# Transposes of the expert and last stages with operands read as fp32r

**Trace summary.** How to read it: one execution, slowest core, us unless ns; L and a number is a source line. 1 busy time by engine, 2 the same in 40 slices (tenths; PEclk the granted TensorE clock), 3 DMA queues, 4 the chain that set the end, 5 groups by cost and what they waited for, 6 DMA issues and landing times.

```text
span 1172.9 us, 19457 instructions
## 1 busy us (share of the span) xinstructions
PE 1120.0 (95%) x6316; PEld 979.7 (84%) x6317; DVE 410.6 (35%) x699; ACT 290.5 (25%) x651; POOL 484.5 (41%) x334
## 2 busy tenths in 40 slices
PE   7999259999999999999999998999999999999998
PEld 6899248888888888888888878999999999999997
DVE  5688542222222222222222234432332422423222
ACT  5788201211211211111111113221121211211211
POOL 6776054188957657483968229510010100100000
PEclk9899669999999999999999999999999999999999
DMA  8898358567533434242534223220020010200000
GB/s 273 261 287 280 101 165 261 172 211 244 180 116 92 132 96 126 86 134 65 157 100 137 89 72 99 73 81 1 1 81 0 19 61 0 80 0 0 27 1 27
DMA packets 61869, 128.74 MB, mean 110 GB/s; under 512 B 12272, under 2 KB 20464, under 8 KB 61840
## 3 DMA queue, kind: packets, MB, share of 16 engines
q0 software_dynamic: 18128, 64.42, 18.4%
q1 hardware_dynamic: 31472, 41.65, 10.7%
q10 hardware_dynamic: 12240, 22.29, 5.8%
HBM read 94.21 MB, written 34.11 MB: 109 GB/s over the span
## 4 chain that ended last, share of the span: by engine, by line
PE 93%; DVE 2%; DMA 2%; ACT 1%; POOL 1%; issue 1%; SPq 0%; ACTq 0%; DVEq 0%; POOLq 0%
PE bank L491 14%; PE bank L493 14%; PE bank L492 14%; PE bank L598 4%; PE bank L600 4%; PE bank L599 4%; PE wide L600 4%; PE wide L598 4%; PE wide L599 4%; PE wide L545 3%; PE wide L616 3%; PE wide L453 3%; PE wide L618 3%; PE wide L617 3%; PE bank L420 2%; PE bank L508 2%
## 5 line engine op out<-in xcount | busy, mean ns | idle before, releaser
L1018 POOL TENSOR_TENSOR wts<-stage,cfs 128x1024 fp32r<-128x1024 f32 x82 | 156.3, 1906 | 140.3 <-PE bank L493 130.0
L1020 POOL TENSOR_TENSOR wts<-stage,wts 128x1024 fp32r<-128x1024 f32 x82 | 196.7, 2399 | 6.4
L787 DVE TENSOR_TENSOR hid<-wide,hid 128x512 fp32r<-128x512 f32 x86 | 59.5, 692 | 266.2 <-ACT hid L919 266.2
L491 PE MATMUL bank<-wts,xin 128*128 x344 | 140.3, 408 | 2.9 <-DVE xin L781 2.9
L491 PE MATMUL bank<-wts,hid 128*128 x344 | 139.5, 406 | 0.4 <-issue 0.4
L919 ACT CAST hid<-wide 128x512 fp32r<-128x512 f32 x86 | 50.5, 587 | 348.0 <-PE wide L545 324.0
L1104 POOL DMA_INDIRECT rest<-ysort,posi x36 | 34.4, 955 | 247.5 <-PE bank L581 237.8
L493 PE MATMUL bank<-wts,xin 128*128 x344 | 136.6, 397 | 0.0
L492 PE MATMUL bank<-wts,xin 128*128 x344 | 136.5, 397 | 0.0
L493 PE MATMUL bank<-wts,hid 128*128 x344 | 135.9, 395 | 0.0
L492 PE MATMUL bank<-wts,hid 128*128 x344 | 135.8, 395 | 0.0
(11 more groups left out here) (122 smaller groups left out, 1884.3 us busy)
## 6 DMA issues: line engine op xcount, KB each, us to landing
stage<-wexp POOLq DMA_DIRECT2D x64, 512.0 KB, 4.1
xsort<-rest SPq DMA_DIRECT2D x43, 256.0 KB, 3.2
ysort<-rest ACTq DMA_DIRECT2D x43, 256.0 KB, 2.1
rest<-xsort ACTq DMA_DIRECT2D x42, 256.0 KB, 2.9
stage<-wffn POOLq DMA_DIRECT2D x18, 512.0 KB, 3.9
arena<-vt SPq DMA_DIRECT2D x24, 260.0 KB, 4.3
arena<-kt SPq DMA_DIRECT2D x24, 256.0 KB, 3.4
arena<-qt SPq DMA_DIRECT2D x24, 192.0 KB, 4.6
```

The costliest lines, as they stand in the source:

```text
L491: pe.matmul(dst, lhs[:, 0, c, :], w_hi_at, start=first, stop=False)
L787: nc.vector.tensor_tensor(hT[:, 1, cs, :], wide[0][:, half, :].rearrange("p (c i) -> p c i", c=4), hT[:, 0, cs, :].bitcast(F32), ALU.subtr ...
L1018: nc.gpsimd.tensor_tensor(hi, stage[u][:], cvec(K_ONE, 1).to_broadcast([P, CH]), ALU.mult).then_inc(w_hi, 1)
L1020: nc.gpsimd.tensor_tensor(lo, stage[u][:], hi.bitcast(F32), ALU.subtract).then_inc(w_lo, 1)
```

**Old kernel.**

| what | before |
|---|---|
| median of three runs | 1170.73 us (1170.62 to 1173.89) |
| profiled execution, time | 1174.69 us |
| profiled execution, span | 1172.9 us |
| TensorE matmul busy | 1120.0 us, 95% of the span |
| weight loads busy (they overlap matmuls) | 979.7 us, 84% |
| VectorE, ScalarE, GpSimd busy | 410.6, 290.5, 484.5 us |
| chain that ended last, TensorE's share | 93% |
| TensorE's granted clock, mean | 0.981 of full speed |

**Reference program.**

```python
def reference(**kwargs):
    ...
    attn_out = _attn_ref(**attn_kwargs)          # 4 x 8 heads x 576 x 64, window 32, dilation 1 or 4
    B, H, S, D = attn_out.shape
    x = np.ascontiguousarray(attn_out.transpose(0, 2, 1, 3)).reshape(B * S, H * D)
    x = _moe_ref(x=x, **moe_kwargs)
    return _moe2_ref(x=x, **moe2_kwargs)

def _moe_ref(x, w_gate, w_noise, noise, w1, w2):  # x 2304 x 512, 8 experts, hidden 1024
    ...
            h = np.maximum(x[mask] @ w1[e], 0.0)
            out[mask] += top2_w[mask, k, None] * (h @ w2[e])
    return out.astype(np.float32)

def _moe2_ref(x, w_gate, w_val, w_out):           # hidden 1536
    g = x @ w_gate
    silu = g * (1.0 / (1.0 + np.exp(-g)))
    val = x @ w_val
    return (silu * val @ w_out).astype(np.float32)
```

**Change tried.** A tile `rest_r` of type fp32r is laid over the same memory as `rest`, and the identity is copied once into an fp32r tile on VectorE. The transposes of `x`, of `h`, of the first gathered tile and of the last stage read the rows through `rest_r`, use the fp32r identity and write PSUM through an fp32r view. The bits of the rows are not rewritten. ScalarE and VectorE read PSUM as float32 as they did. The transposes of attention are unchanged.

```diff
+        ident_r = sb("ident_r", [P, P], F32R)
...
+        raw = ExitStack()
+        rest_r = raw.enter_context(nc.sbuf_tensor("rest_r", [P, REST], F32R))
+        raw.close()
         rest = sb("rest", [P, REST])
...
+        xg_r = rest_r[:, at[0]:at[0] + D]
         xg = later(D)
+        h_r = rest_r[:, at[0]:at[0] + F]
         h_sb = later(F)
...
+        ya_r = [rest_r[:, k * ROW:k * ROW + D] for k in range(GT)]
...
             def turn_x(t, first=False):
-                rows = xg
+                rows = xg_r
                 if first:
-                    rows = gath[0][:, 16:16 + D]
+                    rows = rest_r[:, 16:16 + D]
...
-                    mm = pe.transpose(ps_x[:, c * P:(c + 1) * P], rows[:, c * P:(c + 1) * P], ident)
+                    mm = pe.transpose(ps_x[:, c * P:(c + 1) * P].bitcast(F32R), rows[:, c * P:(c + 1) * P], ident_r[:])
...
-                    mm = pe.transpose(ps_ht[:, half, c * P:(c + 1) * P],
-                                      h_sb[:, (4 * half + c) * P:(4 * half + c + 1) * P], ident)
+                    mm = pe.transpose(ps_ht[:, half, c * P:(c + 1) * P].bitcast(F32R),
+                                      h_r[:, (4 * half + c) * P:(4 * half + c + 1) * P], ident_r[:])
...
             pe.wait_ge(r_tables, 1)
+            pe.wait_ge(eye_copied, 1)
...
-                    mm = pe.transpose(ps_x2[k][:, c * P:(c + 1) * P], ya[k][:, c * P:(c + 1) * P], ident)
+                    mm = pe.transpose(ps_x2[k][:, c * P:(c + 1) * P].bitcast(F32R), ya_r[k][:, c * P:(c + 1) * P], ident_r[:])
...
             dve.wait_ge(const_in, 32)
+            nc.vector.tensor_copy(ident_r[:], ident).then_inc(eye_copied, 1)
             dve.wait_ge(r_const, 64)
```

More of the change, by code:

```diff
@@ L223, in build @@
         r_const = sem("r_const")
+        eye_copied = sem("eye_copied")
         qk_in = [sem(f"qk_in{i}") for i in range(2)]
```

**Effect.** Faster: a run takes 0.65% less time than it did.

| what | before | after |
|---|---|---|
| median | 1172.96 us (1170.62 to 1175.99, 6 runs) | 1165.58 us (1162.55 to 1166.47, 6 runs) |
| profiled execution, span | 1172.9 us | 1163.2 us |
| TensorE matmul busy | 1120.0 us | 1107.3 us |
| mean granted clock | 0.981 | 0.982 |

The ratio is 0.9935, with a 95% interval from 0.9922 to 0.9948: faster by 7.4 us, between 6.1 and 9.1 us. About 20 us were forecast.

The account below looks back on a forecast made before the run. The prediction took TensorE to set the time in the expert and last stages. Its one saving, 588 transposes x 0.035 us = 20.6 us, with nothing for the identity copy, gave 1150 us, range 1141 to 1173 us.

Parts of the forecast that it names:

- fp32 streams the identity at half pace: Changed transposes on TensorE: fp32 was taken to stream the identity at half the fp32r pace, and fp32r to lift this.
- the new price of 0.075 us: Changed transposes: estimated cost of each on fp32r, between 0.058 us (fp32r pace) and 0.08 us (short fp32 matmuls).
- a floor of this kind: Weight load holding short matmuls: fp32 matmuls of 16 columns with 96 columns of weights take 0.08 us each.
- The prediction's way to no gain: Transposes' fp32r weight load on the regular path: 0.107 us each, nothing changes; chance of within 0.3% was 0.32.
- all 588 transposes reach the end: First gather, expert and last stages: TensorE almost never idle, so each transpose's gain arrives undiminished, 588 x 0.035 = 20.6 us.
- the copy of the identity costs nothing: VectorE, once, while it waits for attention's logits: the copy adds nothing to the time.
- no new wait in a tile: Buffers that transposes fill are needed over a microsecond later, so the change brings no new wait.

**Why the prediction was right about the sign and wrong about the size.**

The forecast was 1150 us, 20.6 us faster; the time lies in the upper part of the range given, and the gain is about a third of the forecast.

**The main cause.** The kernel became 7.4 us faster (0.9935, interval 0.9922 to 0.9948) because the twelve transposes of each expert tile take 0.93 instead of 1.14 us of TensorE's queue: a tile went from 12.49 to 12.27 us, and 43 x 0.217 = 9.3 us. With the change in the expert stage alone the kernel was 9.1 us faster than before (0.9915).

**Right: fp32 streams the identity at half pace.** Attention's transposes, which stay fp32, show it in the kernel before. They stream 96 columns over weights of 128 columns; the timeline (start us, duration us) has

```profile
103.23 0.49 PE L442 MATMUL bank<-cfs,arena 96*128 96x96 f32 x4
103.56 0.49 PE L432 MATMUL wide<-cfs,arena 96*128 96x96 f32 x4
```

four in 0.33 us, 0.082 us each, where the expert tiles' 128 columns took 0.109 us: 27 ns for 32 columns. As the weights have 128 columns in both, it is not their load that takes 0.109 us. On fp32r, turning 96 rows instead of 128 shortened the first distance of a burst from 60 to 47 ns: 13 ns for 32 columns, half as much.

**Wrong: the new price of 0.075 us.** This is the step that failed, by size. The prediction put an old transpose at 0.11 us and estimated a new one at 0.075 us: 0.035 us saved each, 0.42 us for the twelve of a tile. A tile's step fell by 0.217 us. The old price held the slow restart behind a burst (the second matmul there follows the first after 0.31 instead of 0.23 us), the new one did not. On that same footing the new price is 0.09 us: 0.93 us a tile and 0.15 us for the two restarts, over twelve. Once streaming takes about 60 ns, the weight load is the longer part. From the third transpose of a burst on they stand 85 ns apart; with 96 rows streamed this stayed at 84 to 88 ns, with weights of 96 columns it fell to 70 ns and a tile to 12.10 us. The prediction had a floor of this kind in its hands, 0.08 us for plain fp32 matmuls over 96 columns of weights, and put its estimate under it. By starts these matmuls stand 85 ns apart, too, behind a first distance of 56 ns. That both floors are 85 ns is a coincidence: one is for 96 columns of weights, the other for 128. The prediction's way to no gain, which scaled that floor to 0.107 us for 128 columns, did not come true either.

The Trainium skill, in "TensorE: Matmul & The Clock Gate", section "Back-to-back issue gap", gives about 81 ns for sustained pairs of a weight load and a 128-column matmul; the 85 ns here lie 4 ns above that. The Trainium skill, on the same page in the section "LDWEIGHTS (loading the stationary operand)", says that a load's time goes with the weights' columns and not with the contracted rows. These runs agree on both: 96 columns of weights gave 70 instead of 85 ns, 96 contracted rows 84 to 88 ns. By the formula of that section of the Trainium skill, 32 columns fewer are worth 27 ns as an estimate; here they were worth 15 ns.

**Wrong: all 588 transposes reach the end.** 516 do. The 72 of the last stage were in the queue without idle time before them, but a wait stood nine matmuls behind them: TensorE there waited for VectorE's low part of the last hidden block before the change too, 0.18 us a group, and since then 0.26 us more. From the first transpose of a group to the matmul behind that wait it took 3.58 us before and takes 3.58 us after; the last stage as a whole took 470.7 us and takes 471.1 us. With VectorE making that low part one operation earlier, the idle time before these matmuls fell from 3.0 to 0.8 us and a group from 77.20 to 76.51 us, of which 0.54 us are that wait and the restart behind it. Zero idle time in front of an operation does not make it critical; the next wait behind it decides.

**Right: the copy of the identity costs nothing, no new wait in a tile.** The copy took 0.21 us at 121.2 us, and TensorE first needs it at 156.0 us. A steady tile's step fell by what its transposes and the restarts behind them saved, within 20 ns.

**What stays open.** In the profiled pair the expert stage fell by 7.5 us (543.5 to 536.0) and not by 9.3. The missing 1.8 us lie around its first tile: a wait of 0.58 us for rows that a DMA loads, and then this, in the profile after (timeline and a table of windows with the granted clock PEclk behind the busy times):

```profile
168.95 0.79 PE L499 MATMUL bank<-wts,xin 128*128 x1 [1.23 <-DVE xin L791]
169.54 0.63 PE L500 MATMUL bank<-wts,xin 128*128 x1
169.97 0.63 PE L501 MATMUL bank<-wts,xin 128*128 x1
```

```profile
169.00:172.20 3.20, 3.20 (x8) 2.52 (x9) 0.33 (x1) 0.00 (x0) 0.95 (x1) 0.50 0.90 319
```

After an idle time of 1.23 us the clock was granted at 0.50, 1.2 GHz, and matmuls stood 0.43 instead of 0.23 us apart until 172.1 us. The kernel before idled there for 1.16 us and kept 2.4 GHz, but its profile has a half clock inside attention instead. Of the five profiled kernels with the change three had this dip at the first tile. From the matmul behind the idle time to the next transpose took 10.02 to 10.04 us in these three and 8.50 us in the other two and in the kernel before, so a dip costs 1.5 us. One without it, the kernel with VectorE's order changed, had an expert stage of 534.2 us, the full 9.3 us less than before. Whether the change makes the dip likelier was not settled. It is a candidate for the difference between 9.3 and 7.4 us in the medians, but not shown to be the cause: the kernel with the change in the expert stage alone had the dip in its profile, too, and was 9.1 us faster.

**What to carry to other kernels.**

In these traces a short matmul's price was the longer of its streaming and its weight load, so halving the streaming gained only down to the load. Read that floor from the starts of the shortest matmuls in the trace, and count the restart behind a burst on both sides or on neither. Before a saving is multiplied by a count, ask in each stage which wait ends next behind the place, and whether it is already waited for. Where stages before the change scatter, compare stage by stage.

**What the runs showed that I had not expected.**

The first two distances of a burst (60 to 65 ns) are not held by the load, the later ones (85 ns) are. Short bursts gain nothing from this all the same: with the slow restart counted, a transpose costs 0.093 us in bursts of four and 0.087 us in bursts of twelve.

Attention and routing, the same in all six profiled kernels but for one copy, ended between 152.6 and 159.8 us. This scatter of 7.2 us is as large as the whole effect, and a single time does not show a change of this size.
